# Forming u in natural order and turning it by way of DRAM and VectorE, in a three-part layer on one core

### What does this kernel compute?

```python
# 1. attention within chunks of 64 tokens; q, k, v: (8 batches, 8 heads, 576, 64)
scores = scale * q_c @ k_c.T                 # 64 x 64 per chunk
attn = exp(scores - max) / (sum + 1e-9)
x = (attn @ v_c), heads side by side         # (8, 576, 512)
# 2. mixing over tokens, then over channels
h = relu(x.T @ w_tok1) @ w_tok2              # w_tok1 (576, 256), w_tok2 (256, 576)
u = x + h.T                                  # (8, 576, 512)
x2 = u + relu(u @ w_ch1) @ w_ch2             # w_ch1 (512, 1536), w_ch2 (1536, 512)
# 3. spatial gating
g = relu(x2 @ w_in); u3, v3 = halves of g    # w_in (512, 1024)
v_s = w_spatial @ layernorm(v3) + b_spatial  # w_spatial (576, 576)
out = (u3 * v_s) @ w_out                     # (8, 576, 512)
```

### What does the change do?

For batches 2 to 7 the jobs UA and UB are replaced by HN.0 to HN.4. HN.t computes h.T for 128 tokens with tokens on the partitions (6 products of 512 columns; the last tile has one more, which adds the remaining rows of x). VectorE adds the high and low parts of x to it, SyncE stores u to DRAM, and u is loaded back in blocks of 32 channels: for part B half of the 16 loads are issued by SyncE and half by GpSimd, for part A all by SyncE. VectorE transposes the 32 x 32 blocks in place (turn_u), ScalarE copies the high part, VectorE subtracts it for the low part (low_of_u). The side jobs of a batch lie earlier than before: the first two SC stand in the part before it, and the last HN at group 17 (19 for batch 2) where UA stood at 21 and 22. The turns of part B stand at groups 21 and 22 (22 and 23 for batch 2), those of part A at groups 9 and 10 of the next part. w_spatial is no longer transposed on TensorE (WT, WR): it is loaded in blocks of 32 columns and turned by VectorE at groups 14 to 18 of part 7. Loads of q, k and the probabilities move too.

```diff
@@ -60,28 +60,55 @@
     NG = len(GROUPS)
-    PLAN = {1: "SC.0 SC.1", 6: "PV.0 SC.2", 9: "PV.1 SC.3", 12: "PV.2 SC.4", 17: "PV.3 PV.4",
-            19: "M.0", 20: "M.1", 21: "UA.0 UA.1", 22: "UA.2 UA.3"}
+    PLAN_1 = {1: "SC.0 SC.1", 6: "PV.0 SC.2", 8: "PV.1 SC.3", 10: "PV.2 SC.4", 14: "PV.3 PV.4",
+              15: "M.0", 16: "M.1", 17: "HN.0 HN.1", 18: "HN.2 HN.3", 19: "HN.4"}
+    PLAN = {1: "PV.0 SC.2", 4: "PV.1 SC.3", 7: "PV.2 SC.4", 12: "PV.3 PV.4",
+            13: "M.0", 14: "M.1", 15: "HN.0 HN.1", 16: "HN.2 HN.3", 17: "HN.4"}
+    NEXT_1 = {20: "SC.0 SC.1"}
+    NEXT = {19: "SC.0 SC.1"}
     TURNS_0 = {22: (2, 1)}
-    TURNS = {5: (1, 2), 8: (1, 3), 11: (1, 4), 18: (2, 0), 19: (2, 1)}
-
-    TURNS_P = {6: 0, 9: 1, 12: 2, 16: 3, 17: 4}
+    TURNS_1 = {5: (1, 2), 7: (1, 3), 9: (1, 4), 18: (2, 0), 19: (2, 1), 23: (2, 2)}
+    TURNS = {3: (1, 3), 6: (1, 4), 17: (2, 0), 18: (2, 1), 23: (2, 2)}
+
+    TURNS_P_1 = {6: 0, 8: 1, 10: 2, 13: 3, 14: 4}
+    TURNS_P = {1: 0, 4: 1, 7: 2, 11: 3, 12: 4}
+
+    TURNS_A = {9: (0, 1), 10: (2, 3)}
+    TURNS_B_1 = {22: (0, 1), 23: (2, 3)}
+    TURNS_B = {21: (0, 1), 22: (2, 3)}
+
+    def turned_at(j, g):
+
+        if 2 <= j < B and g in TURNS_A:
+            return [("A", j, c) for c in TURNS_A[g]]
+        turns = TURNS_B_1 if j == 1 else TURNS_B
+        if 1 <= j < B - 1 and g in turns:
+            return [("B", j + 1, c) for c in turns[g]]
+        return []
+
+    def u_no(part, b, c):
+
+        if part == "B":
+            return 8 * (b - 2) + c + 1
+        return 8 * (b - 2) + 4 + c + 1
     REST_0 = {1: "UB.0 UB.1", 2: "UB.2 UB.3"}
     PLAN_0 = {4: "SC.0", 6: "PT.0", 7: "PV.0 SC.1", 9: "PT.1", 10: "PV.1 SC.2", 12: "PT.2", 13: "PV.2 SC.3", 15: "PT.3",
               16: "PV.3 SC.4", 18: "PT.4", 19: "PV.4", 20: "M.0 M.1", 21: "UA.0 UA.1", 22: "UA.2 UA.3"}
-    REST = {4: "UB.0 UB.1", 5: "UB.2 UB.3"}
-    SPATIAL = {9: "WT.0", 10: "WT.1", 11: "WT.2", 12: "WT.3", 13: "WT.4", 14: "WR.0", 15: "WR.1"}
+    REST_1 = {4: "UB.0 UB.1", 5: "UB.2 UB.3"}
+
+    TURNS_W = {14: 0, 15: 1, 16: 2, 17: 3, 18: 4}
     def behind(j, g):
-        if j > B - 1:
+        if not 0 <= j < B - 1 or not 0 <= g < NG:
             return []
-        side = jobs(j, (REST if j > 0 else REST_0).get(g, ""))
-        if j < B - 1:
-            return side + jobs(j + 1, (PLAN if j > 0 else PLAN_0).get(g, ""))
-        return side + jobs(0, SPATIAL.get(g, ""))
+        side = jobs(j, (REST_0, REST_1, {})[min(j, 2)].get(g, ""))
+        side += jobs(j + 1, (PLAN_0, PLAN_1, PLAN)[min(j, 2)].get(g, ""))
+        if j + 2 < B:
+            side += jobs(j + 2, ({}, NEXT_1, NEXT)[min(j, 2)].get(g, ""))
+        return side
     def moved(b):
...
@@ -198,8 +225,10 @@
         vn, at = place("vn", [P, 2, PAIRS, 2, D], F32, at)
         prob, at = place("prob", [P, 2, C], F32, at)
         p_t, at = place("p_t", [P, PAIRS, P], F32, at)
+        x_nat, _ = place("x_nat", [P, KS, C], F32, at)
         xh, at = place("xh", [P, KS, C], F32R, at)
         xl, at = place("xl", [P, KS, C], F32R, at)
+        u_rem, _ = place("u_rem", [P, C], F32, at)
         x_rem, at = place("x_rem", [P, C], F32R, at)
         mh, at = place("mh", [P, KT, C], F32R, at)
         ml, at = place("ml", [P, KT, C], F32R, at)
...
@@ -469,6 +516,19 @@
             part = src[b, 2 * g + z // 2, t * P:t * P + rows(t), z % 2 * BLK:(z % 2 + 1) * BLK]
             return dst[:, g, :, :], part.rearrange("(j r) e -> r j e", r=BLK)
+
+        def u_block(part, b, c, z):
+
+            s0, s1, j, at_ = share("UA" if part == "B" else "UB", b)
+            dst = ul_raw[j % 2][z * BLK:(z + 1) * BLK, c, at_:at_ + s1 - s0].rearrange("r (k e) -> r k e", e=BLK)
+            c0 = c * P + z * BLK
+            return dst, u_dram[b, s0:s1, c0:c0 + BLK].rearrange("(k r) e -> r k e", r=BLK)
+
+        def u_needs(engine, part, b):
+            s0, s1, j, _ = share("UA" if part == "B" else "UB", b)
+            engine.wait_ge(x2_ready, KC * (j - 1))
+            for t in range(s0 // P, (s1 + P - 1) // P):
+                engine.wait_ge(u_stored[t], DMA * (b - 1))
         SPLIT = [0, S // (2 * P) * P, S]
...
@@ -584,27 +653,60 @@
             for t in range(3):
                 load_k(2, t)
                 load_q(2, t)
+            def u_out(b, t):
+
+                if t < KS:
+                    sp.wait_ge(u_ready, (b - 2) * KS + t + 1)
+                    sp.dma_start(u_dram[b, t * P:(t + 1) * P, :], x_nat[:, t, :]).then_inc(u_stored[t], DMA)
+                else:
+                    sp.wait_ge(sum_x, (b - 1) * NT)
+                    sp.dma_start(u_dram[b, KS * P:S, :], u_rem[REM:P, :]).then_inc(u_stored[t], DMA)
+
+            def u_in(part, b):
+                u_needs(sp, part, b)
+                for c in range(KC):
+                    for z in range(P // BLK if part == "A" else 2):
+                        sp.dma_start(*u_block(part, b, c, z)).then_inc((b_loaded if part == "B" else a_loaded)[c], DMA)
+
+            def load_both(b, t):
+                load_k(b, t)
+                load_q(b, t)
+
             for j in range(1, B - 1):
                 b = j + 1
                 more = b + 1 < B
-                store_x2(j - 1)
+                if j == 1:
+                    store_x2(0)
+                    load_both(b, 3)
+                    load_both(b, 4)
+                else:
+                    load_both(b, 4)
+                    store_x2(j - 1)
+                    u_in("A", j)
+                for t in range(3) if more else ():
+                    load_both(b + 1, t)
+                for t in range(3):
+                    u_out(b, t)
+                u_in("B", b)
                 for t in range(3, NT):
-                    load_k(b, t)
-                    load_q(b, t)
-                for t in range(3) if more else ():
-                    load_k(b + 1, t)
-                    load_q(b + 1, t)
+                    u_out(b, t)
+                if more:
+                    load_both(b + 1, 3)
             store_x2(B - 2)
-            sp.wait_ge(side_full, number["UB", B - 1, KC - 1])
-            sp.dma_start(ws_raw[:, 0:KS, :],
-                         w_spatial[0:KS * P, :].rearrange("(t p) s -> p t s", p=P)).then_inc(ws_loaded, DMA)
-            sp.dma_start(ws_raw[0:REM, KS, :], w_spatial[KS * P:S, :]).then_inc(ws_loaded, DMA)
+            u_in("A", B - 1)
+            sp.wait_ge(side_full, number["HN", B - 1, KS])
+            for t in range(NT):
+                for z in range(P // BLK):
+
+                    c0 = t * P + z * BLK % rows(t)
+                    sp.dma_start(spatial_raw(t)[z * BLK:(z + 1) * BLK, :].rearrange("r (q c) -> r q c", c=BLK),
+                                 w_spatial[:, c0:c0 + BLK].rearrange("(q r) c -> r q c", r=BLK)
+                                 ).then_inc(ws_loaded[t], DMA)
             for c in range(KC):
                 sp.dma_start(winl_raw[:, c, :], w_in[c * P:(c + 1) * P, :]).then_inc(win_loaded, DMA)
             sp.dma_start(bias[:, :], b_spatial[0:S].partition_broadcast(P)).then_inc(bias_loaded, DMA)
-            sp.wait_ge(side_full, number["WR", 0, 1])
             sp.dma_start(woutl_raw[:, :, :], w_out.rearrange("(c p) n -> p c n", p=P)).then_inc(wout_loaded, DMA)
             store_x2(B - 1)
...
@@ -698,14 +800,18 @@
                     nc.gpsimd.tensor_tensor(x2[j % 2][:, c, :], x2[j % 2][:, c, :], ul[j % 2][:, c, :].bitcast(F32),
                                             ALU.add).then_inc(x2_ready, 1)
+            def first_probs(b):
+                for t in range(2):
+                    prob_out(b, t)
+                for t in range(2):
+                    prob_in(b, t)
+
             for j in range(B - 1):
                 if j > 0:
                     add_low(j - 1)
-                    prob_out(j + 1, 0)
-                    prob_out(j + 1, 1)
-                    prob_in(j + 1, 0)
-                    prob_in(j + 1, 1)
+                if j == 1:
+                    first_probs(2)
                 for t in range(2, NT):
                     load_v_next(j + 1, t)
                     if j > 0:
@@ -714,6 +820,13 @@
                 if j + 2 < B:
                     load_v_next(j + 2, 0)
                     load_v_next(j + 2, 1)
+                if j > 0:
+                    u_needs(pool, "B", j + 1)
+                    for c in range(KC):
+                        for z in range(2, P // BLK):
+                            nc.gpsimd.dma_start(*u_block("B", j + 1, c, z)).then_inc(b_rest[c], DMA)
+                    if j + 2 < B:
+                        first_probs(j + 2)
             add_low(B - 2)
             pool.wait_ge(win_loaded, KC * DMA)
             for c in range(KC):
...
@@ -806,8 +920,16 @@
-            QUERIES = {False: (2, 6, 10, 14, 18), True: (5, 8, 12, 16, 20, 0, 3)}
-            TILES = ((1, 3), (1, 4), (2, 0), (2, 1), (2, 2), (1, 1), (1, 2))
+            QUERIES_0 = {5: (1, 3), 8: (1, 4), 12: (2, 0), 16: (2, 1), 20: (2, 2), 0: (1, 1), 3: (1, 2)}
```

(170 more changed lines are left out.)

17 lines of the change are left out of this document (8 added, 9 removed).

### What did one profiled run look like?

The page is one execution under the profiler, slowest core; times in us unless marked ns, Lnnn a source line. Parts: engine busy times, 40 slices in busy tenths (PEclk is TensorE's granted clock), DMA queues, the critical chain, the costliest instruction groups (busy, mean ns, idle before and its releaser), DMA issues.

```text
span 1233.0 us, 20629 instructions
## 1 busy us (share of the span) xinstructions
PE 1216.7 (99%) x8265; PEld 1048.9 (85%) x8265; DVE 544.8 (44%) x1169; ACT 318.3 (26%) x617; POOL 272.0 (22%) x367
## 2 busy tenths in 40 slices
PE   6999999999999999999999999999999999999998
PEld 5878888888888888888888888889989988998997
DVE  5354554463453563453552122155634642562452
ACT  4442211221111121211221121034323332432422
POOL 4571142242332342333231041040000000000000
PEclk9999999999999999999999999999999999999999
DMA  9563243242342351441410301030310210211001
GB/s 230 121 127 64 58 111 65 73 106 51 88 102 41 91 110 28 100 103 26 110 50 29 127 35 35 3 109 1 95 60 1 78 52 26 71 42 43 1 9 69
DMA packets 197215, 84.49 MB, mean 69 GB/s; under 512 B 168064, under 2 KB 177920, under 8 KB 197120
## 3 DMA queue, kind: packets, MB, share of 16 engines
q1 hardware_dynamic: 133088, 53.55, 17.0%
q0 software_dynamic: 10656, 23.61, 6.6%
q10 hardware_dynamic: 53376, 6.02, 3.4%
HBM read 57.13 MB, written 25.95 MB: 67 GB/s over the span
## 4 chain that ended last, share of the span: by engine, by line
PE 96%; SPq 1%; DMA 1%; DVE 1%; ACTq 0%; issue 0%; ACT 0%
PE acc L1338 24%; PE hid L1323 24%; PE acc L1191 15%; PE hid L1191 9%; PE side L1191 9%; PE side L1200 3%; PE side L1233 2%; PE side L1219 2%; PE side L1282 2%; PE side L1266 1%; PE side L1226 1%; SPq L525 1%; DMA k_pro<-in_k 1%; PE side L1229 0%; DMA qn<-in_q 0%; PE hid L1200 0%
## 5 line engine op out<-in xcount | busy, mean ns | idle before, releaser
L988 DVE SCALAR_TENSOR_TENSOR hidl<-hid,hidh 128x512 fp32r<-128x512 f32 x108 | 74.3, 688 | 224.9 <-ACT hidh L781 224.9
L1338 PE MATMUL acc<-hidh,w2h 128*128 128x512 f32 x432 | 171.8, 398 | 0.0
L1338 PE MATMUL acc<-hidh,w2l 128*128 128x512 f32 x432 | 168.7, 390 | 0.0
L1338 PE MATMUL acc<-hidl,w2h 128*128 128x512 f32 x432 | 168.6, 390 | 0.0
L781 ACT ACTIVATE hidh<-hid 128x512 fp32r<-128x512 f32 x108 | 64.6, 598 | 344.1 <-PE hid L1323 344.1
L658 POOL DMA_DIRECT2D vn<-in_v x126 | 77.0, 621 | 91.9 <-PE side L1282 91.8
L1338 PEld LDWEIGHTS acc<-hidh,w2l 128*128 128x128 f32 x432 | 81.2, 188 | 17.2
L1338 PEld LDWEIGHTS acc<-hidh,w2h 128*128 128x128 f32 x432 | 81.2, 188 | 16.9
L1323 PE MATMUL hid<-uh_a,w1h 128*128 128x512 f32 x240 | 94.9, 396 | 0.0
L1338 PEld LDWEIGHTS acc<-hidl,w2h 128*128 128x128 f32 x432 | 81.2, 188 | 15.5
L1323 PE MATMUL hid<-uh_a,w1l 128*128 128x512 f32 x240 | 93.7, 390 | 0.0
(11 more groups left out here) (301 smaller groups left out, 2732.0 us busy)
## 6 DMA issues: line engine op xcount, KB each, us to landing
x2l_raw<-x_scratch SPq DMA_DIRECT2D x32, 256.0 KB, 5.0
out<-out_tile SPq DMA_DIRECT2D x32, 256.0 KB, 2.0
vn<-in_v POOLq DMA_DIRECT2D x126, 64.0 KB, 2.5
kn<-in_k SPq DMA_DIRECT2D x448, 16.0 KB, 2.1
p_scratch<-prob POOLq DMA_DIRECT2D x24, 256.0 KB, 2.5
prob<-p_scratch POOLq DMA_DIRECT2D x96, 64.0 KB, 2.4
qn<-in_q ACTq DMA_DIRECT2D x324, 16.0 KB, 2.1
w1l_raw<-in_moe_w_ch SPq DMA_DIRECT2D x6, 512.0 KB, 5.1
```

The source lines that it names most:

```text
L988: return nc.vector.scalar_tensor_tensor(lo, src, 0.0, hi.bitcast(F32), op0=ALU.max, op1=ALU.subtract)
L1338: last = nc.tensor.matmul(acc[:, c, :], w, x, start=(f == 0 and e == 0), stop=(f == KF - 1 and e == len(ops) - 1))
```

### What were the times without the change?

| | |
|---|---|
| time, median of 3 runs | 1235.84 us (1235.23 to 1239.23) |
| the profiled execution | 1234.86 us, span 1233.0 us |
| granted TensorE clock | 1.00 |
| TensorE (PE) busy | 1216.7 us, 99% |
| VectorE (DVE) busy | 544.8 us, 44% |
| ScalarE (ACT) busy | 318.3 us, 26% |
| GpSimd (POOL) busy | 272.0 us, 22% |
| DMA | 84.49 MB in 197215 packets |

### What was expected?

TensorE was taken to set the time: 21 us saved on u plus about 2.8 us on spatial transposes, 24 us less, with 2 us of waiting allowed, gave 1213.5 us, between 1207 and 1225 us.

### Did it help?

Faster: a run takes 1.7% less time than it did.

The changed kernel takes 1214.43 us, the median of 4 runs (1213.9 to 1215.87), against 1235.81 us before (median of 4 runs, 1235.23 to 1239.23). The ratio is 0.9825 with an interval from 0.9807 to 0.9842, that is 21.4 us or 1.7% faster. The profiled execution took 1213.9 us with a span of 1212.1 us.

What follows compares the result with a forecast made beforehand.

Steps and rivals of the forecast that it cites:

- TensorE sets the time: Channel parts, 60 to 860 us: TensorE, busy 99% of the span at full clock, so work leaving its list shortens the end.
- The narrow work: u of batches 2 to 7: narrow pieces at 10.5 us a batch, 63 us, give way to wide products of 42 us.
- The spatial transposes: Transposes of the spatial weights leave TensorE: four full ones take 0.44 us, in all about 2.8 us saved.
- The waits: TensorE waiting because the way of u by DRAM just fits, most tightly for batch 2: 2 us allowed.
- the new trip of u by DRAM: Store and loads of u, estimated 9 to 12 us, must fit between its third tile and first transpose, 12 to 14 us.
- strongest way to a slower kernel: Late loads hold VectorE at a turn of u, delaying the hidden low part: 5 us in six parts, 30 us, about 1242 us.

### Why was the prediction right, and what in it was not?

The prediction was 1213.5 us and the kernel took 1214.43 us. The reason it gave holds, but two of its terms were off in opposite ways, and that the total came within 1 us is partly luck.

**What bounds the kernel.** The prediction said that TensorE sets the time and that what leaves its list comes off the end. That is the main cause of the 21.4 us. From the start of part 3 to the end of part 8 TensorE was busy throughout in both kernels, and the time fell from 502.1 to 475.8 us. Putting the narrow products and the transposes of u back on TensorE, with the new order of jobs, the store, the loads and the turns all kept (u isn't formed in that run, so it counts for its time alone), brought the time from 1214.43 to 1240.73 us, and parts 3 to 6 from 339.8 to 357.2 us. That run keeps the earlier scores, the fewer evictions from PSUM and the saving on the spatial weights, and is still 5 us slower than the kernel before, so the order and the evictions gave nothing of the gain.

**The work taken away.** The prediction summed 24 us: 63 less 42 us for u, 2.8 us for the spatial weights. TensorE's busy time from part 1 to the end of part 8 fell by 26.1 us (678.9 to 652.8 us). Both terms were too small. The narrow work was taken as 10.5 us a batch from the two batches that were summed, 10.8 and 9.7 us; on the chain of the kernel before, batches 5 and 7 take 11.3 and 12.3 us, and all six 65.1 us. The spatial transposes were taken alone, 2.8 us, but putting them back on TensorE made part 7 3.7 us longer, since the group beside each runs up to 0.26 us longer (2.98 instead of 2.72 us). The sum of the two, 65.1 - 42.2 + 3.7 = 26.6 us, is 0.5 us from the measured 26.1.

Why the wide form is cheaper can be read off the pieces. Six wide products of 512 columns take 1.36 us for 128 tokens by 512 channels, 0.227 us each. The same product in narrow form loses where the cut is small: three products of 64 columns take 0.25 to 0.34 us, more than one of 512 columns, and four transposes of 128 columns take 0.30 us. For batch 4 the narrow products alone cost 7.0 us, hardly more than the 6.8 us of the wide ones; of the 2.7 us that were saved there, 2.4 us are the transposes. For batch 7, cut at 64 and 512 columns, the narrow products cost more as well, 8.3 us. The Trainium skill, "TensorE: Matmul & The Clock Gate", section "Back-to-back issue gap", puts the sustained spacing of a weight load and a product at about 81 ns for 128 columns, and the 75 ns here agree roughly. For 512 columns it has 131 ns sustained and 216 ns for a lone product; here it is 227 ns, so the lower figure doesn't hold for these fp32r products.

**The waits.** The prediction allowed 2 us and put them down to the loads of u, for batch 2. TensorE stood still for 5.4 us in part 1 and at the start of part 2, and none of it was for the loads of u. Part 1 has the attention stages of batch 2 only two groups apart (5.7 us of TensorE between them). In such a stage VectorE takes the maximum, the shift, the sums, the scaling, the low part of x, two transposes of q and k, the hidden low part and only then the turn of the probabilities: 7.1 us from the scores at 165.6 us to 172.7 us. Leaving two of its transposes out in each of two stages shortened the first wait from 1.6 to 0.9 us, but the time by only 0.6 us, to 1213.83 us, since ScalarE's issues of loads and, in the last stage, the probabilities by way of DRAM were close behind. Another 1.6 us is the last "down" of part 1, whose hidden low part stood behind the softmax of two tiles in VectorE's list, 6.6 us from 225.9 to 232.5 us without a gap worth naming. The last 0.6 us, in the first "up" of part 2, is for the low part of u: its data had landed by about 231 us, but VectorE turned the second half of it only behind a transpose of k and one of q (235.1 to 236.4 us). With the narrow work back on TensorE in the new order the waits of parts 1 and 2 were still 4.9 us, so they belong to the order and to VectorE's list, not to the wide products. So the failed step is the size and the cause of the wait: the prediction costed the new trip of u by DRAM and not the closer spacing of the old attention work. No run put the stages of part 1 back to their old spacing, three groups in most places, so how much of the 5.4 us that would give back isn't known.

**The way to the slower side.** The prediction's strongest way to a slower kernel was VectorE, held at a turn by late loads, holding back TensorE in every part and adding 30 us. From part 3 to part 8 TensorE doesn't wait at all. In part 2 the third tile of u is stored from 300.5 us, its loads are in at about 310.4 us, 9.9 us later and inside the 9 to 12 us that were estimated, and the turn stands at 317.9 us: the gap is about 17 us and not 12 to 14. For batch 2, where it was expected to be tightest, it is 15.2 us (217.8 to 233.0 us), and VectorE didn't wait there either. With all 16 loads of a part issued by SyncE its issues took 8.6 us, and parts 1 to 6 took no longer than in the changed kernel (521.6 us against 522.2). The Trainium skill, "DMA: Bandwidth & Descriptors", section "Issuing engines are not separate DMA queues", says that transfers from several engines share the same DMA engines, so that issuing from more of them saves only issue time; the run agrees, as that time was not needed here.

**The balance.** 1235.8 - 26.1 + 5.4 = 1215.1 us, against 1214.4 measured. The prediction had 24 and 2 in these places; the two errors, 2.1 us more saved and 3.4 us more waited, nearly cancelled, which was luck. (Its own terms add up to 1213.8 us rather than 1213.5, and its rows give the store of the probabilities 2.5 us, not 2.4; neither matters here.)

### What carries over to other kernels?

Where TensorE is busy all the time, price a change by the spacing of its pieces on the chain of waits: choose the layout in which its products are widest (512 columns here), and let another engine with room do the transposing, even by way of DRAM, if some 10 us can be found between the last product and the first use. Sum over all cuts, since narrow remainders cost almost as much as wider ones (three products of 64 columns took 0.25 to 0.34 us, of 256 columns 0.35 to 0.43 us). And when jobs are moved closer together to make that room, sum the list of each in-order engine for one stage against TensorE's time between two stages: most of the lost 5.4 us lay there.

### What did the runs show of the hardware?

A wait of TensorE can cost more than itself. Behind waits of 1.6 and 1.2 us in part 1 of the changed kernel the granted clock stayed at 1.00. With the spatial transposes put back on TensorE, a wait of 1.8 us stood in the same part, 13 us behind one of 1.1 us, and the clock was 0.65 over the 4 us after it, a mixture of the full 2.4 GHz and of 1.2 GHz: one group took 4.37 us where it takes 2.96 at the full clock. With all loads of part B issued by SyncE the same happened in part 0: behind a wait of 3.3 us one group took 4.22 us at a granted clock of 0.64. With the narrow work put back a wait of 2.9 us at the same place left the clock at 1.00 and the group at 2.75 us, so the length of the wait alone doesn't decide it. Together with the differing waits themselves, this is why kernels with equal instructions there differed by up to 3.4 us in parts 0 to 2, while parts 3 to 6 repeated within 0.04 us in four kernels (339.72 to 339.76 us).
